# Lower parts of the first mixing inputs one or two slots later, and the second head's bits one slot later

## The diff under test

The lower parts of the four ready-mixed inputs are taken in slots 94, 96, 97 and 98 instead of 92, 94, 96 and 97; the roundings on ScalarE stay in 92, 94, 96 and 97. The bits of the second head (head 1) are made in slot 1 instead of slot 0, on TensorE, ScalarE and VectorE; its two code products stay in slots 2 and 3.

```diff
         def code_slots(h):
 
-            return (2, 3) if h < 4 else (3, 5)
+            return (1, 2) if h == 1 else (2, 3) if h < 4 else (3, 5)
 
         def code_step(s):
 
+            if s == 0:
+                return n_heads, 0
             head = 1 + s // 4 if s < 2 * T else s // T + 2
-            first = 4 * (head - 1) if head < 4 else T * (head - 2)
+            first = max(4 * (head - 1), 1) if head < 4 else T * (head - 2)
             return head, s - first
 
         def first_tile(s):
 
             return {TILES - 4: 0, TILES - 2: 1, TILES: 2, TILES + 1: 3}.get(s, KT)
+
+        def first_tile_lower(s):
+
+            return {TILES - 2: 0, TILES: 1, TILES + 1: 2, TILES + 2: 3}.get(s, KT)
...
-                if first_tile(s) < KT:
-                    first_lower(first_tile(s))
+                if first_tile_lower(s) < KT:
+                    first_lower(first_tile_lower(s))
```

## The computation

```python
# q, k, v: (2, 8, 768, 64), proj: (64, 6)
q_bits = (einsum('bhsd,dk->bhsk', q, proj) > 0)
k_bits = (einsum('bhsd,dk->bhsk', k, proj) > 0)
mask = bucket(q_bits)[:, :, :, None] == bucket(k_bits)[:, :, None, :]
scores = where(mask, scale * matmul(q, k.transpose(0, 1, 3, 2)), -1e9)
attn = softmax(scores)
x = merge_heads(matmul(attn, v))                # (2, 768, 512)
x_prev = shift_by_one_token(x)
xk = mu_k * x + (1.0 - mu_k) * x_prev           # mixing inputs
k2 = maximum(xk @ w_k, 0.0) ** 2
...
```

## Baseline

| What | Value |
| --- | --- |
| Median time | 554.87 us |
| Profiled execution, its own time | 555.35 us |
| Its span in the trace | 553.5 us |
| TensorE matmul busy | 538.2 us (97%) |
| VectorE busy | 354.7 us (64%) |
| ScalarE busy | 320.6 us (58%) |
| GpSimd busy | 282.2 us (51%) |
| TensorE busy from 218 to 227 us | 6.66 of 9.00 us |
| VectorE busy from 218 to 227 us | 8.01 of 9.00 us |
| One L1079, shortest / median / longest of 4 | 548 / 558 / 1721 ns |

### One profiled run, no edit

How to read it: one execution, slowest core, us unless ns; L and a number is a source line. 1 busy time by engine, 2 the same in 40 slices (tenths; PEclk the granted TensorE clock), 3 DMA queues, 4 the chain that set the end, 5 groups by cost and what they waited for, 6 DMA issues and landing times.

```text
span 553.5 us, 9334 instructions
## 1 busy us (share of the span) xinstructions
PE 538.2 (97%) x3182; PEld 516.5 (93%) x3182; DVE 354.7 (64%) x611; ACT 320.6 (58%) x680; POOL 282.2 (51%) x266
## 2 busy tenths in 40 slices
PE   4999999999999999899999999999999999999998
PEld 2899999999999999898999999999989998889996
DVE  4799999999999999769597643642123462134440
ACT  4899999999999998655646544443013312224112
POOL 5777889998999899557082000001996540000000
PEclk9999999999999999999999999999999999999999
DMA  6867787888888551123000000000420001100002
GB/s 158 209 148 184 179 208 199 206 199 201 201 206 198 133 116 30 30 54 128 1 1 1 1 0 0 0 0 8 193 76 1 1 1 57 58 1 0 1 19 96
DMA packets 24462, 48.43 MB, mean 88 GB/s; under 512 B 6220, under 2 KB 8676, under 8 KB 24420
## 3 DMA queue, kind: packets, MB, share of 16 engines
q1 hardware_dynamic: 24196, 47.67, 32.9%
q10 hardware_dynamic: 224, 0.22, 0.1%
HBM read 23.84 MB, written 3.19 MB: 49 GB/s over the span
## 4 chain that ended last, share of the span: by engine, by line
PE 90%; DVE 4%; ACT 2%; issue 2%; POOL 1%; DMA 1%; DVEq 0%; ACTq 0%; POOLq 0%
PE st L705 24%; PE turn L705 21%; PE o_ps L696 12%; PE st L668 12%; PE turn L681 11%; PE o_ps L705 6%; DVE k_lo L1128 1%; PE turn L640 1%; PE st L714 1%; PE turn L649 1%; DMA raw<-in_k_t 1%; PE turn L638 1%; DVE shifted L1074 1%; PE turn L641 1%; DVE row_min L1048 0%
## 5 line engine op out<-in xcount | busy, mean ns | idle before, releaser
L1048 DVE TENSOR_REDUCE row_min<-st 128x1 f32<-128x768 f32 x96 | 91.4, 952 | 15.7 <-PE st L668 15.7
L1054 DVE TENSOR_TENSOR turned_lo<-turn,turned_hi 128x384 fp32r<-128x384 f32 x192 | 97.2, 548 | 3.3 <-ACT turned_hi L870 3.3
L870 ACT ACTIVATE turned_hi<-turn 128x384 fp32r<-128x384 f32 x192 | 84.0, 491 | 13.6 <-PE turn L681 11.6
L857 ACT ACTIVATE prob<-st,row_min 128x768 f32<-128x768 f32 x96 | 87.5, 911 | 4.7 <-DVE row_min L1048 4.3
L681 PE MATMUL turn<-ident,prob 128*128 128x128 f32 x576 | 78.7, 272 | 1.3 <-DVE turned_lo L1054 1.3
L696 PE MATMUL o_ps<-turned_hi,v_pair 128*128 128x384 f32 x192 | 72.9, 380 | 1.0 <-DVE o_sb L1063 1.0
L681 PEld LDWEIGHTS turn<-ident,prob 128*128 128x128 f32 x576 | 68.6, 140 | 5.0 <-DVE turned_lo L1054 1.5
L696 PE MATMUL o_ps<-turned_lo,v_pair 128*128 128x384 f32 x192 | 64.6, 336 | 0.0
L527 POOL TENSOR_SCALAR x_hi<-x_t 128x384 fp32r<-128x384 f32 x16 | 9.2, 577 | 103.3 <-PE st L705 92.1
L668 PE MATMUL st<-xk,xq 128*128 128x384 f32 x192 | 51.4, 349 | 2.4 <-ACT xk L909 1.4
L668 PE MATMUL st<-yk,yq 128*128 128x384 f32 x192 | 50.7, 345 | 0.0
(11 more groups left out here) (219 smaller groups left out, 1391.2 us busy)
## 6 DMA issues: line engine op xcount, KB each, us to landing
raw<-in_q_t SPq DMA_DIRECT2D x16, 192.0 KB, 4.4
v_raw<-in_v SPq DMA_DIRECT2D x16, 192.0 KB, 4.4
o_moved<-o_sb SPq DMA_DIRECT2D x16, 192.0 KB, 2.5
recip_b<-recip_rows SPq DMA_DIRECT2D x16, 192.0 KB, 4.6
raw<-in_k_t SPq DMA_DIRECT2D x15, 192.0 KB, 4.4
xk<-part_hi SPq DMA_DIRECT2D x15, 192.0 KB, 3.1
xq<-part_hi SPq DMA_DIRECT2D x15, 192.0 KB, 3.5
yk<-part_hi SPq DMA_DIRECT2D x15, 192.0 KB, 3.8
```

What stands on the lines that cost most here:

```text
L857: act.activation(prob[:, g % T, :].rearrange("p (c k) -> p c k", c=2), st[g % 2][:, :, 0:HALF], ACT.Exp, scale=-1.0, bias=row_min[:, t:t + ...
L870: act.activation(turned_hi[:, u % 3, n * HALF:(n + 1) * HALF], turn_bank(2 * u + n)[:, 0:HALF], ACT.Copy).then_inc(hi_done, 1)
L1048: dve.tensor_reduce(row_min[:, g % T:g % T + 1], st[g % 2][:, :, 0:HALF], AX_XY, ALU.min).then_inc(min_done, 1)
L1054: dve.tensor_tensor(turned_lo[:, u % 3, cols], turn_bank(2 * u + n)[:, 0:HALF], turned_hi[:, u % 3, cols].bitcast(F32), ALU.subtract).then ...
```

## Timing with the edit

Run time stayed within half a per cent, down by 0.45%.

The kernel after takes 552.62 us against 554.89 us (medians of five runs each); the ratio is 0.9955, with a 95% interval from 0.9944 to 0.9966, so it is faster by 2.3 us. The profiled execution took 553.17 us, its span is 551.4 us.

A forecast was written before the change was run, and what follows sets the result against it. The prediction took TensorE, busy for 97% of the span, as the bound. From 554.87 us it subtracted 2.1 us (lower parts) and 0.45 us (bits), giving 552.3 us, and took 552.4 us, range 551.6 to 553.6 us.

The forecast's parts named there:

- The lower parts, forecast at 2.1 us: Slots 92 to 95: taking tile 0's lower part in slot 94 and tile 1's in 96 saves TensorE 2.1 us.
- The wait for transposes: TensorE's 1.29 us wait, before its next transposes, for a bank VectorE has to empty; it should go whole.
- the 1.05 us for the output copy: TensorE's wait for the output copy, two slots after slot 92's stall; some 0.25 us of the 1.05 us should stay.
- The bits, forecast at 0.45 us: Moving the second head's bits from slot 0 to 1 removes TensorE waits of 0.17 and 0.31 us: about 0.45 us.
- Time won before 238 us should stay won: Behind the attention stage TensorE shows no waits until 238 us, so time won earlier should be kept.
- The way to the other side: Moved lower parts stretch to 1.72 us each, the copy and late products wait: 555.8 us; chance of slower 0.02.

## Review

### Why the time came out as predicted, and where the sum did not

The predicted time, 552.4 us, is close to the 552.62 us measured, against 554.89 us before. Two of its terms were too small, by 0.2 and 0.6 us, and a loss of 1.1 us was missing. They nearly cancel, so that the sum came out this close is in part luck.

- **The main cause of the gain.** VectorE's lower parts of the first two ready-mixed inputs stood in slots 92 and 94, right behind roundings that were not done. VectorE waited 0.45 and 0.54 us there, and the first of these operations took 1.72 us beside GpSimd's scaling (218.40 to 220.67 us), 0.43 us behind whose end it ended; without GpSimd at work it takes 0.55 us. TensorE stood still behind them: it was busy for 6.66 of the 9 us from 218 to 227 us, and for 8.59 us after the change. Moving these two lower parts behind their roundings brought 2.3 us by the end of the attention, the larger part of the gain. The second gain is the second head's bits out of slot 0. With the bits' move alone the kernel took 554.04 us, with the lower parts' move alone 554.01 us, both against 555.00 us; for the lower parts that is net of a loss of 1.1 us.

- **The lower parts, forecast at 2.1 us.** The mechanism was right. TensorE's first value products after the stalls (attention times v) start 3.26 us earlier (226.31 and 223.05 us), of which 0.96 us was there already before them (a score tile at 219.99 and 219.03 us), so this part brought 2.3 us. The wait for transposes went whole; of the 1.05 us for the output copy 0.41 us stayed instead of 0.25 us, as the lower part now ahead of the copy took 0.78 us beside GpSimd's weight splits. The profile's 1.29 us for the transposes undercounts that stall: the value products between the two waits gained 1.67 us on the score tile (222.95 less 220.32 us, less 0.96 us).

- **The bits, forecast at 0.45 us, were worth about 1 us.** This term was mis-sized. It added the idle times that the profile puts in brackets, 0.17 and 0.31 us. But an idle time is counted from the modelled end of the last matmul, while back-to-back matmuls there start every 0.32 us and are shown with 0.52 us each: each pause hides some 0.2 us more, and the first matmul behind one is followed after 0.48 us (12.72 to 13.20 us). That makes 0.37, 0.16 and 0.52 us. From the start of the first score tile to that of the third it is 5.06 us before (10.90 to 15.96 us) and 4.01 us after (10.87 to 14.88 us), a difference of 1.05 us, and the run with the bits alone has 4.01 us too. The Trainium skill, "TensorE: Matmul & The Clock Gate", section "Part 2: What happens when you issue a matmul", says that the drain of one matmul overlaps the fill of the next, so that a stream pays its spacing and not its latency; the trace's starts agree, 0.32 us apart where one matmul is shown with 0.52 us. From about 15 to 17 us on, depending on the execution, such matmuls start 0.17 us apart; the granted clock in the profile reads 1.00 before and behind that point, and no run here shows what changes there.

- **"Time won before 238 us should stay won" failed.** Of the 3.23 us by which the attention ended earlier, 1.1 us was given back before the value products: the first square came 2.13 us earlier (246.65 against 248.78 us). The prediction looked at whether the last two lower parts come before the products that use them, and left out that GpSimd's addition and scaling for head 14 wait for the fourth one. That part lies in slot 98 instead of 97, so the scaling reaches to 236.1 us, into VectorE's first mixing sums, and delays them by 0.5 us; the third sum then starts just behind GpSimd's next addition and takes 2.05 us instead of 0.62 us. VectorE had waits beside GpSimd in the kernel before as well, so from the third sum to the last two lower parts the chain grows by 0.6 us only, from 5.21 to 5.80 us. TensorE's waits for the lower parts of the squares double from 1.1 to 2.2 us. With the last two lower parts back in slots 96 and 97 and all else as after, the waits were 1.1 us and the kernel took 551.63 us. With only the fourth lower part moved to slot 98 in the kernel before, the waits were 2.2 us and it took 556.38 us against 555.00 us.

- **TensorE was not the only bound.** It is busy for 97% of the span, and showed no wait from 227 to 238 us, yet from 238 to 260 us the chain of VectorE and ScalarE sets when the value products can run. TensorE waited 1.1 us for it before the change already, in three waits from 261 to 264 us. What the attention wins reaches the end only as far as that chain starts and runs earlier.

- **The way to the other side** was lower parts that stretch to 1.72 us each where VectorE has no slack, for 555.8 us. They took 0.78, 0.55, 0.55 and 0.52 us.

### What to carry to other kernels

When an operation is moved one slot down an engine's list, follow every engine that waits for its semaphore: here the gain was a third smaller because GpSimd, not TensorE, waited for the last of the moved operations, and was then set beside VectorE's work. Put each remainder a slot behind its rounding only where the rounding is late, and leave the rest where they are. Size a TensorE pause from the starts of the matmuls on both sides and their usual spacing, not from the idle time in brackets alone.

### What the runs showed of the hardware that was not expected

A VectorE operation that reads two tensors from SBUF and starts while a GpSimd operation is at work ended, in the rows here, 0.41 to 0.43 us after GpSimd's end. In the kernel after, the mixing sum that starts at 238.37 us, 0.21 us after GpSimd's addition (238.16 to 240.00 us), ends at 240.42 us, while the shortest of its line takes 0.61 us. The lower part of 1.72 us in the kernel before ended 0.43 us behind GpSimd's scaling, the one of 2.21 us 0.42 us behind GpSimd's addition. In the kernel before, the same sum starts 0.40 us ahead of GpSimd's addition and takes 0.62 us, and the addition takes 1.92 instead of 1.84 us. The order in which the two start decides which VectorE operation is held back, and by how much: a shift of 0.5 us in VectorE's list became a loss of 1.1 us. The Trainium skill, "SBUF — State Buffer", section "SBUF: two separate sides", says that the port pair shared by VectorE and GpSimd is an exclusive lock, held for a whole instruction by whichever starts first, where the VectorE operation has two inputs in SBUF and GpSimd's reads SBUF; the rows of VectorE agree with it. VectorE's lower parts of the transposes, which read one operand from PSUM, kept to 0.51 us each (1.02 us for two) beside GpSimd's addition for head 14, from 235.58 us in the kernel before with the fourth lower part late, as they do where GpSimd is idle (from 228.69 us in the kernel before).
